# Expert loops with one turn more at both ends, router products a slot late, and five lengths for TensorE's first expert stage

**Profiler page.** How to read it: one execution, slowest core, us unless ns; L and a number is a source line. 1 busy time by engine, 2 the same in 40 slices (tenths; PEclk the granted TensorE clock), 3 DMA queues, 4 the chain that set the end, 5 groups by cost and what they waited for, 6 DMA issues and landing times.

```text
span 791.3 us, 15830 instructions
## 1 busy us (share of the span) xinstructions
PE 657.5 (83%) x4754; PEld 603.4 (76%) x4754; DVE 494.9 (63%) x1169; ACT 406.7 (51%) x747; POOL 284.0 (36%) x315
## 2 busy tenths in 40 slices
PE   0678878998989992689999999999970699999993
PEld 0377767887878881688898999999860699999992
DVE  5564685979797655354575746746624466677770
ACT  7665587787876430253553635635520345455550
POOL 4304113251514143322526344352126435255531
PEclk9889799999999995689999999999995699999997
DMA  8431442525232601333525235344122255555630
GB/s 285 115 120 42 122 162 66 139 83 162 83 83 82 202 33 51 105 109 115 178 59 193 90 139 190 107 144 160 34 76 69 72 190 187 177 197 185 206 101 20
DMA packets 68580, 97.61 MB, mean 123 GB/s; under 512 B 28194, under 2 KB 51244, under 8 KB 68524
## 3 DMA queue, kind: packets, MB, share of 16 engines
q1 hardware_dynamic: 58028, 82.06, 32.5%
q0 software_dynamic: 10496, 14.84, 5.8%
HBM read 86.79 MB, written 21.04 MB: 136 GB/s over the span
## 4 chain that ended last, share of the span: by engine, by line
PE 67%; DVE 9%; ACT 8%; issue 8%; DMA 3%; POOL 2%; SPq 0%; POOLq 0%; DVEq 0%; ACTq 0%
PE bank L1788 8%; PE bank L1789 8%; PE bank L1790 8%; PE bank L1805 5%; PE bank L1806 5%; PE bank L1807 5%; PE bank L1821 3%; PE bank L1823 3%; PE bank L1822 3%; PE bank L1835 3%; PE bank L1619 3%; PE bank L1776 2%; PE bank L1633 2%; PE bank L1650 2%; PE bank L1576 2%
## 5 line engine op out<-in xcount | busy, mean ns | idle before, releaser
L1788 PE MATMUL bank<-xh,w1h 128*128 128x256 f32 (+3 forms) x384 | 124.9, 325 | 11.9 <-issue 5.8
L938 ACT ACTIVATE hh<-bank 128x256 fp32r<-128x256 f32 (+3 forms) x128 | 57.8, 451 | 135.9 <-PE bank L1790 135.6
L1789 PE MATMUL bank<-xh,w1l 128*128 128x256 f32 (+3 forms) x384 | 123.2, 321 | 0.0
L1790 PE MATMUL bank<-xl,w1h 128*128 128x256 f32 (+3 forms) x384 | 123.0, 320 | 0.0
L1367 DVE SCALAR_TENSOR_TENSOR hl<-bank,hh 128x256 fp32r<-128x256 f32 (+3 forms) x128 | 64.9, 507 | 61.6 <-ACT hh L938 54.0
L620 POOL DMA_INDIRECT out<-yg,idx_o x64 | 69.7, 1089 | 79.7 <-DVE yg L1428 48.0
L1788 PEld LDWEIGHTS bank<-xh,w1h 128*128 128x128 f32 x384 | 74.4, 194 | 17.0 <-issue 15.9
L1789 PEld LDWEIGHTS bank<-xh,w1l 128*128 128x128 f32 x384 | 74.5, 194 | 1.0
L1790 PEld LDWEIGHTS bank<-xl,w1h 128*128 128x128 f32 x384 | 74.4, 194 | 1.1
L1200 DVE TENSOR_TENSOR w2l<-raw,w2h 128x384 fp32r<-128x384 f32 x128 | 70.9, 554 | 0.0
L1805 PE MATMUL bank<-hh,w2h 128*128 128x384 f32 (+1 forms) x192 | 68.5, 357 | 1.4 <-issue 1.1
(11 more groups left out here) (230 smaller groups left out, 1640.6 us busy)
## 6 DMA issues: line engine op xcount, KB each, us to landing
raw<-in_moe_w SPq DMA_DIRECT2D x32, 1536.0 KB, 6.9
a_t<-in_a SPq DMA_DIRECT2D x24, 384.0 KB, 4.7
qk_t<-in_qk SPq DMA_DIRECT2D x24, 384.0 KB, 3.4
x_a<-ysb SPq DMA_DIRECT2D x24, 196.0 KB, 1.9
vt<-in_v SPq DMA_DIRECT2D x24, 192.0 KB, 3.6
list<-nobody SPq DMA_DIRECT2D x2, 1536.0 KB, 8.0
out<-yg,idx_o POOLq DMA_INDIRECT x64, 2.6
xg<-x_a,idx_g POOLq DMA_INDIRECT x32, 5.5
```

Source lines behind the costliest of these rows:

```text
L938: a_.activation(hh[:, f, 0:n], U[f % 3][:, 0:n], ACT.Relu).then_inc(s_hh[m], 1)
L1788: t.matmul(U[f % 3][:, 0:n], wh, xh[:, k_, 0:n], start=k_ == 0, stop=False)
L1789: t.matmul(U[f % 3][:, 0:n], wl, xh[:, k_, 0:n], start=False, stop=False)
L1790: i = t.matmul(U[f % 3][:, 0:n], wh, xl[:, k_, 0:n], start=False, stop=k_ == KC - 1)
```

**Old kernel.**

| what | us |
|---|---|
| median of 3 runs (802.42 to 805.0) | 804.97 |
| profiled execution, its own time | 792.97 |
| its span | 791.3 |
| TensorE matmul busy, share of the span | 657.5 (83%) |
| VectorE busy | 494.9 (63%) |
| ScalarE busy | 406.7 (51%) |
| wait of the second stage's first transposes for their gather | 26.2 |
| `results`, three token tiles (18 matmuls), in the chain | 2.10 |
| `results`, four token tiles (24 matmuls), in the chain | 3.63 |

**Computes.**

```
x   = attention(q, k, v, a_re, a_im)                 # scan over 768 steps, 32 heads
idx = argmax(normalised x @ normalised emb.T / tau)
for e in 8 experts:                                  # first stage
    out[idx==e] = gate * (relu(x[idx==e] @ w1[e]) @ w2[e])
do  = out @ w_skip > 0                               # second router reads the first stage's output
idx2 = argmax((out[do]) @ w_gate)
for e in 8 experts:                                  # second stage
    final[rows of e] = out + gate2 * (relu(out @ w1[e]) @ w2[e])
```

**Modification.** Both of TensorE's expert loops get a turn that only loads the first rows, so that `rows_in` stands once, inside the loop. In the first stage the loop also gets a last turn: `results` of a slot moves behind the first two feature blocks of the next slot's `up`, always runs over four whole tiles, and signals tile by tile. VectorE takes the scores, picks, goes on with `up_low`, and scales the rows (`results`) before the last two blocks. GpSimd sends back two tiles of rows, then the list entries, then the other two tiles. The lengths of the first stage become 384, 400, 432, 512 for all engines, and TensorE has a fifth, 368. The table gets one bit more per slot for it.

```diff
-    SIZES = ((320, 384, 448, 512), (256, 320, 384, 512))
+    SIZES = ((384, 400, 432, 512), (256, 320, 384, 512))
+    LEVELS = ((368, 384, 400, 432, 512), SIZES[1])
...
                 def scatter(s, par):
                     if m == 0:
-                        pool.wait_ge(s_row, s + 1)
-                        for j in range(TJ):
+                        for j in range(2):
+                            pool.wait_ge(s_row, KC * s + j + 6)
                             rows_back(j, s, par)
                         pool.wait_ge(s_empty, 33)
                         pool.wait_ge(s_send, s + 1)
                         for j in range(TJ):
                             g.indirect_dma_start(list_of[1], ...)
+                        pool.wait_ge(s_row, KC * s + KC + 5)
+                        for j in range(2, TJ):
+                            rows_back(j, s, par)
...
# VectorE, first stage
-                        up_low(s, range(0, FC - 2))
+                        with dve.If(used > s):
+                            up_low(s, range(0, 2))
                         with dve.If(s > 0):
+                            scores(s - 1)
                             pick_next(s - 1)
-                        up_low(s, range(FC - 2, FC))
-                        margins(s, par)
+                        with dve.If(used > s):
+                            up_low(s, range(2, FC - 2))
+                        with dve.If(s > 0):
+                            results(s - 1, 1 - par, ((code * 4) >> (s * 2)) & 3)
+                        with dve.If(used > s):
+                            up_low(s, range(FC - 2, FC))
+                            margins(s, par)
...
-                        results(s, par)
...
# TensorE
+                def by_level(k_, part):
+                    for i_, n in enumerate(LEVELS[m]):
+                        with pe.If(k_ == i_):
+                            part(n)
...
+                def results(i):
+                    pe.wait_ge(s_atb, i)
+                    pe.wait_ge(s_yw, KC * i)
+                    for j in range(TJ):
+                        for d_ in range(KC):
+                            x = t.matmul(R[j][:, d_ * GE:(d_ + 1) * GE], yw[:, d_, j * P:(j + 1) * P], gate_w[:, d_, :], start=True, stop=True)
+                        x.then_inc(s_res, 1)
...
+                    if m == 0:
+                        with pe.If(ends > i):
+                            by_level(k_, lambda n: up(i, n, range(0, 2)))
+                        with pe.If(i > 1):
+                            results(i)
+                        with pe.If(ends > i):
+                            by_level(k_, lambda n: up(i, n, range(2, FC)))
+                        with pe.If(i > 1):
+                            rank_next(i)
+                        with pe.If(ends == i):
+                            count_next()
+                        with pe.If(ends > i):
+                            by_level(k_, lambda n: down_a(i, n, (0,)))
+                            with pe.If(used > i):
+                                rows_in(i, side_of)
+                            by_level(k_, lambda n: down_a(i, n, (1, 2)))
...
-                with pe.Fori(0, NS + 1, 2) as t_:
+                with pe.Fori(0, NS + 2, 2) as t_:
```

More of the change, by code:

```diff
@@ L130, in build @@
         var_w = const("var_w", [P, 14])
-        code_f = const("code_f", [P, 2])
+        fin_w = const("fin_w", [P, 14])
+        pw2 = const("pw2", [P, 14])
+        code_f = const("code_f", [P, 3])
+        bound = const("bound", [P, 2, 3])
         N1 = NS + 4
         VAR, RUN, BASE, END, USED, CODE = 0, N1, 2 * N1, 3 * N1, 3 * N1 + E, 3 * N1 + E + 1
-        tab_of = [const(f"tab{m}", [P, CODE + 2], I32) for m in range(2)]
+        tab_of = [const(f"tab{m}", [P, CODE + 3], I32) for m in range(2)]
         ok_of = [const(f"ok{m}", [P, TJ + N1 * TJ]) for m in range(2)]
@@ L144, in build @@
         s_t = {n: const(n, [P, N1]) for n in ("s_ex", "s_base", "s_tot", "s_n", "s_cnt", "s_low")}
+        s_gl = const("s_gl", [P, N1 * 3])
         s_vi = const("s_vi", [P, N1], I32)
@@ L524, in _ @@
             g.memset(tiny[:, :], 1e-19).then_inc(s_free[1], 2)
[L525 to L528, removed]
+            g.memset(oh_b[:, :, :], 0.0).then_inc(s_atb, 2)
+            g.memset(lg_b[:, :, :], 0.0).then_inc(s_ohb, 1)
+            g.memset(minus[:, :], -1.0).then_inc(s_res, TJ)
+            g.memset(pay[:, :, :, :], 0).then_inc(s_yw, KC)
             for i in range(14):
-                g.memset(pw[:, i:i + 1], float(4 ** (i % 7)))
-            g.memset(sum_a[:, :], 0.0)
-            g.memset(sum_b[:, :], 0.0).then_inc(s_sumb, 1)
+                i_ = g.memset(pw[:, i:i + 1], float(4 ** (i % 7)))
+                if i < 2:
+                    i_.then_inc(s_hl[i], FC)
+                elif i < 4:
+                    i_.then_inc(s_w2l[i - 2], FC)
+                elif i == 4:
+                    i_.then_inc(s_row, 5)
+            g.memset(sum_a[:, :], 0.0).then_inc(s_yg[1], TJ)
+            g.memset(sum_b[:, :], 0.0).then_inc(s_sumb, 2)
             pool.wait_ge(s_iota, 2)
@@ L609, in next_gather @@
                     elif s:
-                        pool.wait_ge(s_yg[m], TJ * s)
+                        pool.wait_ge(s_yg[m], TJ * s + TJ)
                     pool.wait_ge(s_xT[m], KC * (s + 1))
@@ L964, in down_out @@
                 def down_out(s, d_):
[L966 to L969, removed]
+                    act.wait_ge(s_o[m], KC * s + d_ + 1)
+                    a_.activation(yw[:, d_, :], DN[d_ % 2][:, :], ACT.Copy).then_inc(s_yw, 1)
                 def next_high(i, run):
@@ L1026, in link @@
                 dve.wait_ge(s_chain, chain[0])
+            for m in range(2):
+                for i in range(3):
+                    d.memset(bound[:, m, i:i + 1], float(SIZES[m][i]))
+            for i in range(14):
+                d.memset(pw2[:, i:i + 1], float(2 ** i))
             for clean in (T[0], T[1], PL, PY, PTH, PU):
@@ L1302, in _ @@
                 ex, base, tot, n_of, cnt, low = (s_t[n] for n in ("s_ex", "s_base", "s_tot", "s_n", "s_cnt", "s_low"))
+                nl = [P, N1, 3]
+                gl = s_gl[:, :].rearrange("p (s l) -> p s l", l=3)
                 dve.wait_ge(s_count, m + 1)
@@ L1328, in _ @@
                 d.tensor_tensor(ok[:, TJ:TJ + N1 * TJ].rearrange("p (s j) -> p s j", j=TJ), bc(place_f[:, :], nj, 1), bc(cnt[:, :], nj, 2), ALU.is_lt)
[L1329 to L1334, removed]
+                d.tensor_scalar(fin_w[:, :], cnt[:, 0:14], float(LEVELS[m][0]), None, ALU.is_gt)
+                link(d.tensor_tensor(gl, bc(cnt[:, :], nl, 2), bc(bound[:, m, :], nl, 1), ALU.is_gt))
+                link(d.reduce_sum(low[:, :], gl, AX.X))
+                d.tensor_tensor(fin_w[:, :], fin_w[:, :], pw2[:, :], ALU.mult)
+                link(d.tensor_tensor(var_w[:, :], low[:, 0:14], pw[:, :], ALU.mult))
+                d.reduce_sum(code_f[:, 2:3], fin_w[:, :], AX.X)
+                link(d.reduce_sum(code_f[:, 0:2], var_w[:, :].rearrange("p (k s) -> p k s", s=7), AX.X))
+                d.tensor_copy(tab[:, CODE:CODE + 3], code_f[:, :])
                 d.tensor_copy(tab[:, USED:USED + 1], e8["e_end"][:, E - 1:E]).then_inc(s_tab, 1)
@@ L1416, in gate, with scores, results @@
                     d.reciprocal(gate_a[:, :], inv_a[:, :]).then_inc(s_ga, 1)
[L1418 to L1425, removed]
+                rows_of_ = [R[j][:, 0:KC * GE].rearrange("p (c w) -> p c w", w=GE) for j in range(TJ)]
+                def scores(s):
+                    dve.wait_ge(s_ga, s + 1)
+                    for j in range(TJ):
+                        dve.wait_ge(s_res, TJ * s + TJ + j + 1)
+                        x = d.reduce_sum(lg_b[:, j, :], rows_of_[j][:, :, P:GE].rearrange("p c e -> p e c"), AX.X)
+                    x.then_inc(s_lgr, 1)
+                def results(s, par, four_tiles):
                     def scaled(j):
                         return d.tensor_scalar(yg[:, bass.ds(par, 1), j, :].rearrange("p o (c w) -> p (o c) w", w=P), rows_of_[j][:, :, 0:P], gate_a[:, j:j + 1], None, ALU.mult)
[L1430 to L1441, removed]
+                    scaled(0).then_inc(s_row, 1)
+                    scaled(1).then_inc(s_row, 1)
+                    with dve.If(four_tiles > 0):
                         scaled(3)
@@ L1475, in pick_next, with place_next @@
                     d.tensor_tensor(oh_b[:, :, :], bc(ch_b[:, :], four, 2), first, ALU.is_equal).then_inc(s_ohb, 1)
-                def place_next(s, par, last=False):
+                def place_next(s, par):
                     dve.wait_ge(s_rankb, s + 1)
@@ L1482, in place_next @@
                     d.reduce_sum(all_b[:, :], oh_b[:, :, :].rearrange("p t e -> p e t"), AX.X).then_inc(s_allb, 1)
[L1483 to L1487, removed]
+                    with dve.If(used > s + 1):
+                        dve.wait_ge(s_allb, s + 1)
```

(150 more changed lines are left out.)

4 lines of the change are left out of this document (2 added, 2 removed).

**Forecast.** The prediction took TensorE to bound the kernel where the change acts. Lengths 9 us off, run-time choices 6 us back and an earlier start behind the last slot 4 us off made 7 us off: 798 us, between 790 and 807.

**Outcome.** Change in run time: +14.6%.

The changed kernel takes 922.07 us against 804.18 us, 1.146 times as long (95% interval 1.140 to 1.151): 118 us slower. The profiled execution took 924.84 us with a span of 923.2.

The account below looks back on a forecast made before the run.

Parts of the forecast that it names:

- two extra sets of length tests: Every TensorE turn: tests expose over a microsecond each, some 20 us over eight slots against 13 saved, 812 us; slower: chance 0.16.
- Lengths: First expert stage: one long slot falls to 400 columns, two to 432, about half the short ones to 368; 9 us off.
- price of 0.07 us per column: First-stage slots: 34.6 us at 448 columns against 29.9 us at 384 gives about 0.07 us per column.
- Late router products: First-stage slots: moving them hides little; a second run-time choice of length costs 0.75 us on each of eight slots, 6 us back.
- The wait at the slot boundaries that was to stay: Before the next slot's first matmul: 1.08 us of issue should stay, now bare behind the down products.
- Behind the last slot: After the last slot: GpSimd's list entries, their readback and the gather start about 4 us earlier, all on the path.
- the sum: Whole kernel: 9 - 6 + 4 = 7 us off, giving 798 us.

**Why the prediction was wrong.**

The prediction was 798 us, between 790 and 807. The measured 922.07 lies 115 us above the range.

**The main cause.** TensorE's code for the first expert loop no longer stays on the chip between turns and is fetched again in each turn. The instruction queue of TensorE moves 106 packets of 16.4 KB instead of 30: nine in each slot but the last, where the kernel before moves none from 363 to 620 us. With only the bodies for 512 columns taken out (the copies of the products for a length that no slot has), the kernel took 806.35 us (1.002 times before) with 29 packets. In the kernel before, such a body that is never run, added to the loop, brought 914.24 us and 96 packets. Nothing that the change executes is needed for the loss.

**How the loss comes about.** Against the run without the unused bodies, whose trace has the same 1458 matmul records in the slots, the changed kernel's slots take 363 us instead of 255. 74 us of that are idle: TensorE waits for nothing that the trace names, some 4.5 to 9 us ahead of a slot's first product with `w1` and up to 3.6 us ahead of products with `w2`. The other 34 us are the same products running slower: with an idle stretch in every slot the granted clock of the stage is 0.86 instead of 0.99. In the last slot, behind 8.89 us of idleness, the granted clock is 0.52 for a stretch of 6 us, about the 1.2 GHz level instead of 2.4, and products of 432 columns follow every 0.36 us, where 448 columns took 0.20 before. Another 9 us lie between the landing of the first gather and the first product, 24.3 us instead of 14.8.

The Trainium skill, "Runtime: NRT & Kernel Launch", section "Instruction fetch mechanics", states that TensorE's instruction memory holds 128 KiB, which is 2048 instructions, and is refilled in blocks of 16 KiB. The traces agree on the block: 1.74 MB in 106 packets are 16.4 KB each. The same section of the Trainium skill states that a taken branch to a target outside the current window of two blocks has to wait for that block to be fetched. The traces agree on such a wait where the changed kernel's loop turns: of 8.48 and 8.89 us, with three packets setting out in each. They do not agree on a window of two blocks: the kernel before moved seven packets from 320 to 363 us, in its first turn, and then ran seven slots without one.

**The step that failed.** The prediction had "two extra sets of length tests" per turn as the strongest danger, some 20 us and 812 us in all, and took its size from the 1.08 us that TensorE waited for nothing visible at one slot boundary of the kernel before. It priced code by what is executed. All of these tests but the one for the fifth length are executed in the run without the unused bodies as well, and that one stands at 1.002. What a body costs by lying in the loop had no term; it measured 116 us (922.07 less 806.35). The trace of before had a place to ask: the queue of instructions moved nothing from 363 to 620 us, while the loop went round, so the loop's code had stayed.

**The first turn, a second missing term.** The prediction gave nothing to the turn that only loads the first rows. With the unused bodies out, taking out that turn in both loops brought 806.35 down to 786.87 us, 18 us relative to the runs of before beside them. In the trace with the turn, 7.10 and 4.41 us pass without a releaser before the first transposes and before the first product; without it, 0.46 us and less. The number of packets is 29 either way. With the turn, three of them set out within the 7.10 us and one within the 4.41 us, so TensorE stood while packets of its code were on their way; which code it waited for the trace does not show.

**The terms that were there.** Lengths: 9 us were expected, from one slot at 400 columns, two at 432 and some at 368. The slots in fact took 400, 400 and 432, and one took 368. The prediction's price of 0.07 us per column came from two slots that also differ in their router products (3.63 and 2.10 us) and in a wait of 0.82 us; without these the difference is 4.05 us, 0.063 per column. The lengths alone in the kernel before, without 368, gave 5 us by the ratio (0.9935, interval 0.990 to 0.997) where the price of 0.07 gives 8: the right sign and a size that the forecast overstated. Late router products: 6 us were expected back. With unused bodies and first turn out the eight slots took 254.5 us against 263.1, 8.6 less, where the 128 columns fewer come to 8.1 at 0.063 us: of the 6 us nothing is left to see. The wait at the slot boundaries that was to stay did not: ahead of a slot's first product with `w1`, TensorE waited without a releaser 1.1 us in all in that kernel against 5.5 before. Behind the last slot: the list entries were expected 4 us earlier, and went out 3.8 us earlier counted from the end of the router products (6.1 against 9.9 us). From there the gain shrank, with the last two row stores now issued between the entries and their readback and the landing of the last one (3.35 us) in the chain: the second stage's first product came 2.0 us earlier, 30.0 us behind the router products instead of 32.0.

So the rest of the change gains: without the unused bodies and the first turn the kernel is 1.8% faster than before (ratio 0.982, interval 0.975 to 0.990), about 14 us where the sum had 7. The changed kernel as it stands lost all of that and 118 us more, 116 of it to code fetched again.

**What stays open.** Where the border lies. Nothing is lost with half a body more in the loop of the kernel before (805.65 us), all at once with a whole one (914.24); one body ahead of the loop costs the same (912.52), two cost nothing (806.0). So the position of the loop counts in that kernel. But a forecast from the position failed twice in the changed kernel: 30 instructions that are never run ahead of its loop left it at 926.0 us, and 56 at 931.21, with nine packets a slot as without them. Whether its loop is too long in any position, or the count of its place was wrong, was not settled.

**What to carry to other kernels.**

A run-time choice among unrolled bodies can cost by the code that lies in the loop, run or not: nothing here with half a body more, 14% with a whole one. Before adding a body, look at the packets of the engine's instruction queue while the loop runs: if there are none, its code stays on the chip, and the profile says nothing about how much more will fit. A test that costs little is to add code behind a false condition, or to take out a body that the data never take, and to look at the packets and at the waits that no engine ends.

**What was not expected of the hardware.**

In these runs the step was all or nothing: 74 instructions more in the loop of the kernel before changed the time by 0.2%, 151 by 14%, and a body of the same 72 products ahead of the loop by the same 14%. Of the 117 us that the changed kernel takes longer than the one without the unused bodies in its slots (108) and ahead of the first (9), about two thirds are waiting; the rest goes with the clock, which was 0.86 over the stage instead of 0.99, with TensorE idle once or twice in each slot, so that products with nothing changed about them took 34 us more in sum.
